# Weight pieces of a three-stage fp32 kernel: order of sums, splits and stores, and one Strassen product accumulated onto another's bank

## The chip, the cores and the metric

The kernel runs on one core of one Trainium2 chip. The metric is the device time of one execution in microseconds (us); lower is better. The kernel before takes 1481.69 us (median of three runs, 1480.85 to 1483.50).

## The reference

Three layers follow each other on 8 batches of 576 tokens with 512 features, all in fp32:

```
attn:  p_packed = softmax(p k^T / 8) v        # 8 heads, 32 packed rows
       x = softmax(q p_packed^T / 8) p_packed
moe:   xk, xr = token-shift mixes of x
       x2 = sigmoid(xr w_r) * (relu(xk w_k)^2 w_v)
moe2:  u = x2 + (token mixing of x2 through U [576x32] and V [32x576])
       out = u + relu(u w_ch1) w_ch2          # 512 -> 2048 -> 512
```

## The kernel before, in words

TensorE multiplies each fp32 operand as a high and a low part (hi, lo), three matmuls for one product of tiles. There are five engines with a program each; all walk the same list of items in order (`everything`, with `first_items`, `chunk_plan`, `b_plan`), and each executes those items that are its own. An engine that waits in one item therefore holds up all its later ones.

Part A works on four pairs of batches. A pair has three chunks and a chunk 17 slots: 8 "k" slots, 3 "r" slots and 6 "v" slots of matmuls (`SLOTS`); beside them run the attention of the next pair, and the mixes and splits of the next chunk. The last pair (kind LAST, slots 0 to 50) has no attention beside it. It is there that the weights of the last layer are prepared.

Part B (`pair_plan`) computes the last layer by Strassen's scheme: seven products instead of eight. It has 5 blocks of columns (p = 0 to 4; the first three 512 wide, the others 384), each with two groups g of hidden features. A group has a stage 1 (`m1`: 4 units i of 7 products, in the order R11, T1, T2, R21, T3, R22, T4) and a stage 2 (`m2`: 28 entries, product by product, 4 entries each). An entry is six matmuls. For an entry SyncE loads 256 KB of prepared weights into a ring of 11 slots. The products of a unit or stage lie in three banks named X, Y, Z on each of two sides. In stage 1, "ea" (ScalarE) copies R11 out of X, "ez" (ScalarE) copies T1 out of Z to `hid_z`, "eb" (VectorE) adds X and `hid_z` to `hid_b` after T2, and c11, c22, c12 (VectorE) and c21 (ScalarE) form the four results; "t" items form sums of results. In stage 2 VectorE adds 16 banks per group into `acc` (`dve_sum`, L1162), and splits each operand (`split`: L1137 on ScalarE for hi, L1143 on VectorE for lo), three entries ahead of the matmuls.

The prepared weights are made in 32 pieces ("ws" items; n = 0 to 31). Per piece: GpSimd loads four 128 x 128 tiles (`load_piece`: two DMAs for a piece of w_ch1, three for one of w_ch2; L1211 to L1217), and forms three combinations with four additions (`pool_piece`, L1223 to L1228), so that there are seven tiles; ScalarE writes their hi part (`act_piece`, L1249), VectorE their lo part (`dve_piece`, L1254), and SyncE stores the whole, 896 KB in 896 runs of 1 KB, to DRAM (`store_piece`, L1346). Pieces 0 to 19 are early: three slots of buffers, in slots 4 + 3n/2 of the last pair. Pieces 20 to 31 are late: two slots of buffers, at `LATE_SPOTS` of block 0, group 0 (six spots in stage 1, units 1 to 3, and six in stage 2, entries 3, 7, ... 23). At such a place ScalarE and VectorE both do their half, and the store stands two slots (early) or one spot (late) behind.

GpSimd's order in `pool_pieces` before, with 3 or 2 slots:

```
for n in range(first, end):
    if n + slots - 1 < end:
        if n > first:
            pool.wait_ge(piece_lo, n)      # lo part of piece n-1 done
        load_piece(pool, n + slots - 1)
    pool_piece(pool, n)
```

Of the kernel before, what the change touches and what calls it, by code (L numbers as in the profile page):

```python
# [69 lines left out]
NPROD = 7  # L70
# [137 lines left out]
BANK_OF = "XZXYXYX"  # L208
FRESH = (R11, T1, R21, R22)
CHAIN = (T2, T3, T4)  # L210


def entry(p, g, pos, i, stage):
# [7 lines left out]
SUMS = [("11", "X", j) for j in range(2)] + [("12", "Z", j) for j in range(2)] + [("22", "Z", j) for j in range(2)] \  # L221
    + [(out_, bank, j) for out_, bank in (("12", "X"), ("11", "Y"), ("22", "X"), ("12", "Y"), ("21", "X")) for j in range(2)]
# [3 lines left out]
READY = {R11: SUMS[0:2], T1: SUMS[2:6], T2: SUMS[6:8], R21: SUMS[8:10], T3: SUMS[10:12], R22: SUMS[12:14],  # L226
         T4: SUMS[14:16]}

TILES = [("11", 0), ("11", 1), ("22", 0), ("22", 1), ("12", 0), ("12", 1), ("21", 0), ("21", 1)]
LAST_SUM = {"11": "Y", "22": "X", "12": "Y", "21": "X"}  # L230


LATE_SPOTS = [(0, 1, 1), (0, 1, 5), (0, 2, 2), (0, 2, 6), (0, 3, 1), (0, 3, 5)] + [(1, 0, e) for e in range(3, 27, 4)]
# [6 lines left out]
def late_pieces(spot):  # L240


    at = LATE_SPOTS.index(spot)
    items = [("ws_split", PIECES - LATE + at)]
    if at > 0:
        items.append(("ws_store", PIECES - LATE + at - 1))
    return items


def pair_plan(p, left, turns):  # L250
# [3 lines left out]
    for g in range(NG):  # L254
# [120 lines left out]
def build(nc, q, k, v, p, mu_k, mu_r, w_k, w_v, w_r, u, vv, w1, w2, out):  # L375
# [82 lines left out]
    trio = [{"X": (2, 3, 4), "Y": (4, 2, 3), "Z": (3, 4, 2)}, {"X": (5, 6, 7), "Y": (7, 5, 6), "Z": (6, 7, 5)}]  # L458

    def role(st, side, name):  # L460
        return bank[trio[side][name][st % 3]]
# [541 lines left out]
    def pe_m1(pe, p, g, i, pos):  # L1003
# [38 lines left out]
    def act_m1(act, item, p):  # L1042
# [18 lines left out]
    def dve_m1(dve, item, p):  # L1061
# [3 lines left out]
        if kind == "eb":  # L1065
            dve.wait_ge(prod_ps, entry(p, g, T2, i, 0) + 1)
            dve.wait_ge(p5_ok, no + 1)
            nc.vector.tensor_tensor(hid_b[:, 0:w], of("X"), hid_z[:, 0:w], ALU.add).then_inc(b_ok, 1)  # L1068
        elif kind == "c11":
# [30 lines left out]
    def pe_m2(pe, p, g, pos, i):  # L1100
# [117 lines left out]

    def pool_piece(pool, n):
# [102 lines left out]
    def _(sp):  # L1322
# [15 lines left out]
        def store_piece(n):  # L1338
            slot, _ = piece_slot(n)
            product, g, i, half = piece_no(n)  # L1340
            sp.wait_ge(piece_lo, n + 1)
            if product == 0:
                to = w1_dram[NU * g + i, :, :, half, :]
            else:
                to = w2_dram[g, :, :, i, half, :].rearrange("a p n -> p a n")
            sp.dma_start(to, piece_out[slot][:, :, :, :].bitcast(F32).rearrange("p a h n -> p a (h n)")  # L1346
                         ).then_inc(piece_stored[slot], 16)

# [41 lines left out]
        def do_a(item, g, c):  # L1390
# [27 lines left out]
            elif item[0] == "ws_store":  # L1418
                store_piece(item[1])

        def do_b(item, p):
# [8 lines left out]
            elif item[0] == "ws_store":  # L1430
                store_piece(item[1])
# [120 lines left out]
    def _(act):  # L1552
# [22 lines left out]
        def do_a(item, g, c):  # L1575
# [23 lines left out]
            elif item[0] == "ws_split":  # L1599
                act_piece(act, item[1])  # L1600

        def do_b(item, p):
            if item[0] in ("ea", "ez", "relu", "c21"):
# [7 lines left out]
            elif item[0] == "ws_split":  # L1611
# [9 lines left out]
    def _(dve):  # L1621
# [18 lines left out]
        def do_a(item, g, c):  # L1640
# [22 lines left out]
            elif item[0] == "ws_split":  # L1663
                dve_piece(dve, item[1])

        def do_b(item, p):
            if item[0] in ("eb", "c11", "c22", "c12", "t"):
# [9 lines left out]
            elif item[0] == "ws_split":  # L1677
# [29 lines left out]
```

## Time and profile before

| | |
|---|---|
| median, lowest, highest of 3 runs | 1481.69, 1480.85, 1483.50 us |
| profiled execution's own time | 1482.97 us |
| its span, first to last instruction | 1480.9 us |
| TensorE matmul busy | 1333.2 us (90%) |
| VectorE, ScalarE, GpSimd busy | 976.5 (66%), 679.0 (46%), 218.4 us (15%) |
| mean granted TensorE clock | 0.967 |

The span lies 2.1 us below the execution's time. A busy TensorE is not TensorE at its peak: the matmuls' ends are modelled. The clock of a stretch is a share of full speed (2.4 GHz). On GpSimd, spans are rough. "12 <- X" behind a row says that the engine stood idle for 12 us before it, until X.

### The profile page before, as it was taken

Reading aid. Unit: us, or ns where it says so; the run is one execution under the profiler, and the core shown is the slowest. Engines: PE = TensorE matmul, PEld = TensorE weight load, DVE = VectorE, ACT = ScalarE, POOL = GpSimd, SP = SyncE. Lnnn points to the kernel's source line nnn. Section 1 sums busy time; section 2 is a strip of 40 time slices with the busy share of each in tenths; the row PEclk is TensorE's granted clock in tenths of the full one; section 3 lists DMA queues with packets and bytes.
Section 4 is the critical chain, followed back from the end, with each engine's and each line's share of the span. In section 5 each row is a group of like instructions: output and inputs, shape, how many; then the busy total and the mean of one; then the engine's idle time right before and its main releaser. Section 6 shows DMA issues by size and latency. Waiting matters only on the chain.

```text
span 1480.9 us, 21260 instructions
## 1 busy us (share of the span) xinstructions
PE 1333.2 (90%) x7592; PEld 1130.9 (76%) x7592; DVE 976.5 (66%) x1609; ACT 679.0 (46%) x1200; POOL 218.4 (15%) x294
## 2 busy tenths in 40 slices
PE   2379999999999996779978999999999999999996
PEld 1268787788878885668766878887788879899996
DVE  2767667666666655463667596857876587677766
ACT  1445464454545444344444454435444454354443
POOL 2700000000000036542354120002000010010000
PEclk9699999999999998889989999999999999999998
DMA  7744243323322036655689758875687668988986
GB/s 144 179 85 81 66 89 72 85 50 76 72 75 47 20 106 208 196 197 165 223 279 325 223 164 234 229 214 185 186 231 218 204 184 254 255 274 238 265 269 152
DMA packets 372456, 252.50 MB, mean 171 GB/s; under 512 B 249280, under 2 KB 286176, under 8 KB 372352
## 3 DMA queue, kind: packets, MB, share of 16 engines
q1 hardware_dynamic: 361056, 235.58, 56.6%
q0 software_dynamic: 4960, 13.79, 3.0%
q10 hardware_dynamic: 6336, 1.77, 0.6%
q8 instruction: 62, 1.02, 0.3%
q14 instruction: 42, 0.34, 0.1%
HBM read 201.25 MB, written 49.81 MB: 170 GB/s over the span
## 4 chain that ended last, share of the span: by engine, by line
PE 66%; DVE 13%; POOL 5%; SPq 5%; DMA 4%; ACT 4%; issue 3%; DVEq 0%; ACTq 0%; POOLq 0%
PE bank L1037 23%; PE bank L1119 17%; PE bank L779 10%; PE bank L793 8%; PE bank L758 3%; SPq L1289 3%; DVE mixed L731 2%; DVE hid_parts L1143 2%; DMA w_parts<-late_out 2%; DVE piece_out L1254 1%; DVE acc L1162 1%; PE bank L862 1%; DMA w_ring<-w_parts 1%; ACT piece_out L1249 1%; PE bank L932 1%
## 5 line engine op out<-in xcount | busy, mean ns | idle before, releaser
L1119 PE MATMUL bank<-hid_parts,w_ring 128*128 128x512 f32 (+1 forms) x1680 | 361.6, 371 | 17.1 <-DVE hid_parts L1143 7.5
L1037 PE MATMUL bank<-u_parts,w_ring 128*128 128x512 f32 (+1 forms) x1680 | 359.8, 372 | 10.4 <-DVE hid L1068 5.1
L1119 PEld LDWEIGHTS bank<-hid_parts,w_ring 128*128 128x128 f32 x1680 | 301.4, 188 | 75.8 <-issue 31.6
L1037 PEld LDWEIGHTS bank<-u_parts,w_ring 128*128 128x128 f32 x1680 | 309.0, 190 | 51.3 <-issue 12.2
L1137 ACT ACTIVATE hid_parts<-hid_raw 128x512 fp32r<-128x512 f32 (+1 forms) x280 | 164.0, 588 | 152.6 <-PE bank L1119 150.5
L1143 DVE TENSOR_TENSOR hid_parts<-hid_raw,hid_parts 128x512 fp32r<-128x512 f32 (+1 forms) x280 | 184.8, 665 | 47.5 <-ACT hid_parts L1137 43.9
L779 PE MATMUL bank<-xk_hi,wk_hi 128*128 128x384 f32 x384 | 132.8, 346 | 15.5 <-DVE xk_lo L750 8.7
L779 PE MATMUL bank<-xk_lo,wk_hi 128*128 128x384 f32 x384 | 130.3, 339 | 0.0
L779 PE MATMUL bank<-xk_hi,wk_lo 128*128 128x384 f32 x384 | 130.2, 339 | 0.0
L793 PE MATMUL bank<-wv_hi,k_hi 128*128 128x512 f32 x288 | 116.9, 406 | 1.1 <-DVE k_lo L829 1.1
L793 PE MATMUL bank<-wv_lo,k_hi 128*128 128x512 f32 x288 | 115.5, 401 | 0.0
L793 PE MATMUL bank<-wv_hi,k_lo 128*128 128x512 f32 x288 | 115.2, 400 | 0.0
L1162 DVE TENSOR_TENSOR acc<-bank,acc 128x512 f32<-128x512 f32 (+1 forms) x160 | 98.9, 629 | 7.5 <-PE bank L1119 7.4
L836 DVE TENSOR_TENSOR square<-square 128x384 f32<-128x384 f32 x96 | 54.4, 567 | 72.8 <-ACT square L813 72.5
L813 ACT ACTIVATE square<-bank 128x384 f32<-128x384 f32 x96 | 46.9, 488 | 115.7 <-PE bank L779 99.4
L1056 ACT ACTIVATE hid_raw<-hid_raw 128x512 f32<-128x512 f32 (+1 forms) x80 | 47.0, 588 | 104.3 <-DVE hid_raw L1071 85.9
L779 PEld LDWEIGHTS bank<-xk_hi,wk_hi 128*128 128x128 f32 x384 | 73.4, 191 | 24.5 <-issue 12.3
L731 DVE SCALAR_TENSOR_TENSOR mixed<-x,mu,mixed 128x384 f32<-128x384 f32 x96 | 58.4, 670 | 33.1 <-ACT mixed L718 33.0
L961 POOL TENSOR_TENSOR u_sums<-acc 128x512 f32<-128x512 f32 (+1 forms) x10 | 11.8, 1180 | 430.0 <-ACT acc L950 430.0
L779 PEld LDWEIGHTS bank<-xk_lo,wk_hi 128*128 128x128 f32 x384 | 73.4, 191 | 1.1
L779 PEld LDWEIGHTS bank<-xk_hi,wk_lo 128*128 128x128 f32 x384 | 73.4, 191 | 0.0
L793 PEld LDWEIGHTS bank<-wv_hi,k_hi 128*128 128x128 f32 x288 | 56.4, 196 | 18.7 <-issue 4.2
(155 smaller groups left out, 1883.1 us busy)
## 6 DMA issues: line engine op xcount, KB each, us to landing
w_ring<-w_parts SPq DMA_DIRECT2D x560, 256.0 KB, 3.8
w_parts<-piece_out SPq DMA_DIRECT2D x20, 896.0 KB, 4.9
w_parts<-late_out SPq DMA_DIRECT2D x12, 896.0 KB, 6.3
x_scratch<-x SPq DMA_DIRECT2D x36, 256.0 KB, 2.0
kq_parts<-in_k SPq DMA_DIRECT2D x120, 72.0 KB, 2.5
kq_parts<-in_q SPq DMA_DIRECT2D x112, 72.0 KB, 2.2
v_rows<-in_v SPq DMA_DIRECT2D x56, 128.0 KB
out_dram<-acc SPq DMA_DIRECT2D x84, 64.0 KB, 3.1
```

Source lines behind the costliest of these rows:

```text
L731: last = nc.vector.scalar_tensor_tensor(out3, segments(c, ft, 0), mu[:, which, ft:ft + 1], out3, ALU.mult, ALU.add)
L758: last = nc.tensor.matmul(bank, a, b_, start=(done == 0), stop=(done == 3 * n_terms - 1))
L779: last = nc.tensor.matmul(bank[:, 0:CHUNK], wk[a][:, ct, at * P:(at + 1) * P], xk[b_][:, ct, :], start=(ct == 0 and a == 0 and b_ == 0), s ...
L793: last = nc.tensor.matmul(bank, k2[a][:, f, at * P:(at + 1) * P], wv[b_][:, f, :], start=(f == 0 and a == 0 and b_ == 0), stop=(f == NFA - ...
L813: nc.scalar.activation(square[:, at % 2, :], bank[:, 0:CHUNK], ACT.Relu).then_inc(k_ev, 1)
L836: nc.vector.tensor_tensor(square[:, at % 2, :], square[:, at % 2, :], square[:, at % 2, :], ALU.mult).then_inc(squared, 1)
L1037: last = nc.tensor.matmul(to, wring[:, e % RW, ct, a, :], uc[:, pos, b, ct, 0:w], start=(pos in FRESH and ct == 0 and a == 0 and b == 0), ...
L1056: nc.scalar.activation(h, h, ACT.Relu).then_inc(relu_ok, 1)
L1119: last = nc.tensor.matmul(role(st, j, BANK_OF[pos])[:, 0:w], wring[:, e % RW, j, a, :], hid[:, no % RH, b, 0:w], start=(pos in FRESH and i ...
L1137: nc.scalar.activation(hid[:, no % RH, 0, 0:w], raw[:, pos, i, 0:w], ACT.Copy).then_inc(hid_hi, 1)
L1143: nc.vector.tensor_tensor(hid[:, no % RH, 1, 0:w], raw[:, pos, i, 0:w], hid[:, no % RH, 0, 0:w].bitcast(F32), ALU.subtract).then_inc(hid_l ...
L1162: nc.vector.tensor_tensor(to, role(st, j, name)[:, 0:w], to, ALU.add).then_inc(sum_ok, 1)
```

## The change

Four things change.

1. GpSimd's order for pieces: the additions of piece n come first, then the store of piece n-1 (after its lo part), then the next load. The wait on the lo part moves into the store. The last store follows the loop.
2. The store moves from SyncE's queue to GpSimd's.
3. The two halves get separate places: ScalarE's hi part at slot 4 + 7n/5, VectorE's lo part one slot later (late: one spot later). The late spots of stage 2 move from entries 3, 7, ... 23 to 3, 6, ... 18, 21 (and 24, which has no work).
4. Product R22 is accumulated onto T1's bank Z instead of a fresh Y. "eb" becomes a plain copy of X on ScalarE; c12 reads Z. X and Y swap their banks from stage to stage, Z keeps its own. Stage 2 needs 14 additions per group instead of 16 (T1's bank goes only to "22" at its own turn, and with R22 to "12").

```
-        at = 4 + 3 * n // 2
-        plan.setdefault(at, []).append(("ws_split", n))
-        plan.setdefault(at + 2, []).append(("ws_store", n))
+        at = 4 + 7 * n // 5
+        plan.setdefault(at, []).append(("ws_hi", n))
+        plan.setdefault(at + 1, []).append(("ws_lo", n))
...
-BANK_OF = "XZXYXYX"
-FRESH = (R11, T1, R21, R22)
-CHAIN = (T2, T3, T4)
+BANK_OF = "XZXYXZX"
+FRESH = (R11, T1, R21)
+CHAIN = (T2, T3, R22, T4)
...
-LATE_SPOTS = [... six of stage 1 ...] + [(1, 0, e) for e in range(3, 27, 4)]
+LATE_SPOTS = [... six of stage 1 ...] + [(1, 0, e) for e in range(3, 19, 3)] + [(1, 0, 21), (1, 0, 24)]
...
         elif pos == T1:
-            pe.wait_ge(p5_ok, no - 1)
+            pe.wait_ge(c12_ok, no - 1)
         elif pos == R21:
-            pe.wait_ge(c12_ok, no - 1)
+            pe.wait_ge(c11_ok, no - 1)
...
         elif pos == R22:
-            pe.wait_ge(c11_ok, no + 1)
+            pe.wait_ge(p5_ok, no + 1)
...
+        elif kind == "eb":                    # on ScalarE
+            act.wait_ge(prod_ps, entry(p, g, T2, i, 0) + 1)
+            ge(act, t_ok, 4 * no - 2)
+            nc.scalar.activation(hid_b[:, 0:w], role(st, side, "X")[:, 0:w], ACT.Copy).then_inc(b_ok, 1)
...
+    def store_piece(pool, n):
+        slot, _ = piece_slot(n)
+        product, g, i, half = piece_no(n)
+        pool.wait_ge(piece_lo, n + 1)
+        ...
+        pool.dma_start(to, piece_out[slot][:, :, :, :].bitcast(F32).rearrange("p a h n -> p a (h n)")
+                       ).then_inc(piece_stored[slot], 16)
...
         for n in range(first, end):
+            pool_piece(pool, n)
+            if n > first:
+                store_piece(pool, n - 1)
             if n + slots - 1 < end:
-                if n > first:
-                    pool.wait_ge(piece_lo, n)
                 load_piece(pool, n + slots - 1)
-            pool_piece(pool, n)
+        store_piece(pool, end - 1)
```

## Rows read from the trace of the kernel before

**Rows 1.** Page, part 4: the chain that ended last, by engine.

```profile
PE 66%; DVE 13%; POOL 5%; SPq 5%; DMA 4%; ACT 4%; issue 3%; DVEq 0%; ACTq 0%; POOLq 0%
```

**Rows 2.** Windows; columns: stretch, length, busy per engine, clock, DMA share, GB/s.

```profile
540.50:658.10 117.60, 85.04 (x359) 70.97 (x358) 62.13 (x80) 49.01 (x80) 68.26 (x118) 0.87 0.60 192
658.10:710.30 52.20, 48.60 (x253) 42.15 (x252) 23.55 (x36) 23.76 (x46) 11.55 (x10) 1.00 0.50 166
710.30:768.70 58.40, 49.30 (x188) 38.88 (x189) 32.74 (x46) 24.17 (x38) 26.70 (x47) 0.88 0.82 267
768.70:810.20 41.50, 36.27 (x151) 27.68 (x152) 32.85 (x46) 18.50 (x29) 20.74 (x34) 1.00 1.00 324
854.30:896.50 42.20, 40.11 (x170) 30.98 (x169) 39.84 (x60) 24.44 (x42) 8.26 (x5) 1.00 0.60 172
896.50:934.50 38.00, 38.00 (x169) 31.48 (x168) 24.05 (x36) 15.14 (x25) 0.00 (x0) 1.00 0.84 243
```

**Rows 3.** Waits, whole span: engine and line, waited for: us, times, longest.

```profile
ACT piece_out L1249 <- POOL piece_raw L1228: 57.1, 18, 4.7
...
POOL piece_raw L1211 <- DVE piece_out L1254: 32.3, 9, 13.0
```

**Rows 4.** Tiles piece_raw and piece_out: min/median/max ns, first and last start.

```profile
L1249 ACT ACTIVATE piece_out<-piece_raw x20: 937/950/957, 540.5 to 651.5; 128x896 fp32r<-128x896 f32 x20
L1254 DVE TENSOR_TENSOR piece_out<-piece_raw,piece_out x20: 1077/1093/1344, 541.5 to 653.0; 128x896 fp32r<-128x896 f32 x20
L1211 POOL DMA_DIRECT2D piece_raw<-in_moe_w_ch x12: 720/720/765, 523.7 to 641.5; - x12
L1215 POOL DMA_DIRECT2D piece_raw<-in_moe_w_ch x8: 552/553/565, 573.2 to 617.4; - x8
L1217 POOL DMA_DIRECT2D piece_raw<-in_moe_w_ch x8: 710/710/712, 574.3 to 618.5; - x8
```

**Rows 5.** Groups by line: the longest and the shortest of the four GpSimd additions; mean ns.

```profile
L1224 POOL TENSOR_TENSOR piece_raw<-piece_raw 128x128 f32<-128x128 f32 x20 | 11.5, 573 | 0.0
...
L1223 POOL TENSOR_TENSOR piece_raw<-piece_raw 128x128 f32<-128x128 f32 x20 | 10.9, 545 | 0.3
```

**Rows 6.** Timeline of ScalarE and VectorE near the last early pieces.

```profile
645.46 0.95 ACT L1249 ACTIVATE piece_out<-piece_raw 128x896 fp32r<-128x896 f32 x1 [3.34 <-POOL piece_raw L1228]
...
647.53 0.94 DVE L873 TENSOR_TENSOR x2s_lo<-x,x2s_hi 128x512 fp32r<-128x512 f32 x1
```

**Rows 7.** Timeline of GpSimd, its other DMA issues: start, us.

```profile
4.65 0.77 POOL L1471 DMA_DIRECT2D u_stage<-in_moe_U  x1
...
32.93 0.55 POOL L1480 DMA_DIRECT2D stage_x<-in_moe_w_k  x1
```

**Rows 8.** Tile late_out on ScalarE; timeline of GpSimd at the first and last late load.

```profile
L1249 ACT ACTIVATE late_out<-late_raw x12: 934/950/956, 725.4 to 804.4; 128x896 fp32r<-128x896 f32 x12
...
713.00 0.72 POOL L1212 DMA_DIRECT2D late_raw<-in_moe_w_ch  x1
...
716.28 0.45 POOL L1223 TENSOR_TENSOR late_raw<-late_raw 128x128 f32<-128x128 f32 x1 [1.11 <-DMA late_raw<-in_moe_w_ch]
...
795.33 0.71 POOL L1217 DMA_DIRECT2D late_raw<-in_moe_w_ch  x1
...
800.50 0.92 POOL L1223 TENSOR_TENSOR late_raw<-late_raw 128x128 f32<-128x128 f32 x1 [2.11 <-DMA late_raw<-in_moe_w_ch]
```

**Rows 9.** DMA issues: KB each, median us from issue to landing.

```profile
w_parts<-piece_out SPq DMA_DIRECT2D x20, 896.0 KB, 4.9
w_parts<-late_out SPq DMA_DIRECT2D x12, 896.0 KB, 6.3
```

**Rows 10.** Timeline of TensorE where part B begins.

```profile
710.33 4.42 PE L1037 MATMUL bank<-u_parts,w_ring 128*128 128x512 f32 x12 [1.82 <-DVE x L847]
```

**Rows 11.** Groups by line: the accumulations of stage 2 and "ea".

```profile
L1162 DVE TENSOR_TENSOR acc<-bank,acc 128x512 f32<-128x512 f32 (+1 forms) x160 | 98.9, 629 | 7.5 <-PE bank L1119 7.4
...
L1047 ACT ACTIVATE hid_raw<-bank 128x512 f32<-128x512 f32 (+1 forms) x40 | 22.3, 556 | 56.3 <-PE bank L1037 56.3
```

More of the change, by code:

```diff
@@ L218 @@
 NENTRY = NPROD * NU * 2 * NG * NB
-SUMS = [("11", "X", j) for j in range(2)] + [("12", "Z", j) for j in range(2)] + [("22", "Z", j) for j in range(2)] \
-    + [(out_, bank, j) for out_, bank in (("12", "X"), ("11", "Y"), ("22", "X"), ("12", "Y"), ("21", "X")) for j in range(2)]
+SUMS = [(out_, bank, j) for out_, bank in (("11", "X"), ("22", "Z"), ("12", "X"), ("11", "Y"), ("22", "X"), ("12", "Z"),
+                                           ("21", "X")) for j in range(2)]
 SUM_AT = {one: i for i, one in enumerate(SUMS)}
 NSUM = len(SUMS)
-READY = {R11: SUMS[0:2], T1: SUMS[2:6], T2: SUMS[6:8], R21: SUMS[8:10], T3: SUMS[10:12], R22: SUMS[12:14],
-         T4: SUMS[14:16]}
+READY = {pos: SUMS[2 * pos:2 * pos + 2] for pos in range(NPROD)}
 TILES = [("11", 0), ("11", 1), ("22", 0), ("22", 1), ("12", 0), ("12", 1), ("21", 0), ("21", 1)]
-LAST_SUM = {"11": "Y", "22": "X", "12": "Y", "21": "X"}
-LATE_SPOTS = [(0, 1, 1), (0, 1, 5), (0, 2, 2), (0, 2, 6), (0, 3, 1), (0, 3, 5)] + [(1, 0, e) for e in range(3, 27, 4)]
+LAST_SUM = {"11": "Y", "22": "X", "12": "Z", "21": "X"}
+LATE_SPOTS = [(0, 1, 1), (0, 1, 5), (0, 2, 2), (0, 2, 6), (0, 3, 1), (0, 3, 5)] + [(1, 0, e) for e in range(3, 19, 3)] + [(1, 0, 21), (1, 0, 24)]
 U_SPOTS = [(0, 1), (0, 4), (1, 1), (1, 4), (2, 5), (3, 1), (3, 3), (3, 5)]
@@ L243, in late_pieces @@
     at = LATE_SPOTS.index(spot)
-    items = [("ws_split", PIECES - LATE + at)]
-    if at > 0:
-        items.append(("ws_store", PIECES - LATE + at - 1))
+    items = []
+    for kind, after in (("ws_lo", 1), ("ws_hi", 0)):
+        if 0 <= at - after < LATE:
+            items.append((kind, PIECES - LATE + at - after))
     return items
@@ L455, in build @@
     u_bank = bank[0:2]
-    trio = [{"X": (2, 3, 4), "Y": (4, 2, 3), "Z": (3, 4, 2)}, {"X": (5, 6, 7), "Y": (7, 5, 6), "Z": (6, 7, 5)}]
+    trio = [{"X": (2, 4), "Y": (4, 2), "Z": (3, 3)}, {"X": (7, 5), "Y": (5, 7), "Z": (6, 6)}]
     def role(st, side, name):
-        return bank[trio[side][name][st % 3]]
+        return bank[trio[side][name][st % 2]]
     const_in, zeroed = sem("const_in"), sem("zeroed")
@@ L1012, in pe_m1 @@
             if st > 0:
-                last = {R11: ("22", "Z"), T1: ("12", "Y"), R21: ("21", "X")}[pos]
+                last = {R11: ("11", "Y"), T1: ("12", "Z"), R21: ("21", "X")}[pos]
                 pe.wait_ge(sum_ok, sum_no(p, g, 0) - NSUM + SUM_AT[last + (side,)] + 1)
-            elif (pos, i) == (R21, 1):
+            elif (pos, i) == (R11, 1):
                 pe.wait_ge(g_hi, B)
@@ L1064, in dve_m1 @@
         of = lambda name: role(st, side, name)[:, 0:w]
[L1065 to L1069, printed above, removed]
+        if kind == "c11":
             dve.wait_ge(prod_ps, entry(p, g, R21, i, 0) + 1)
@@ L1081, in dve_m1 @@
             dve.wait_ge(b_ok, no + 1)
-            nc.vector.tensor_tensor(hid_b[:, 0:w], of("Y"), hid_b[:, 0:w], ALU.add).then_inc(c12_ok, 1)
+            nc.vector.tensor_tensor(hid_b[:, 0:w], of("Z"), hid_b[:, 0:w], ALU.add).then_inc(c12_ok, 1)
         elif kind == "t":
@@ L1108, in pe_m2 @@
             if pos == R11:
-                pe.wait_ge(p5_ok, final)
+                pe.wait_ge(c11_ok, final)
             elif pos == T1:
@@ L1114, in pe_m2 @@
             else:
-                before = {T2: R11, T3: T2, R22: R21, T4: T3}[pos]
-                pe.wait_ge(sum_ok, base + SUM_AT[READY[before][-1]] + 1)
+                read = {T2: R11, T3: T2, R22: T1, T4: T3}[pos]
+                pe.wait_ge(sum_ok, base + SUM_AT[READY[read][-1]] + 1)
         for j in range(2):
@@ L1217, in load_piece @@
             pool.dma_start(r[:, 4:8:3, :], cols(fb)).then_inc(piece_in[slot], 16)
+    def store_piece(pool, n):
+        slot, _ = piece_slot(n)
+        product, g, i, half = piece_no(n)
+        pool.wait_ge(piece_lo, n + 1)
+        if product == 0:
+            to = w1_dram[NU * g + i, :, :, half, :]
+        else:
+            to = w2_dram[g, :, :, i, half, :].rearrange("a p n -> p a n")
+        pool.dma_start(to, piece_out[slot][:, :, :, :].bitcast(F32).rearrange("p a h n -> p a (h n)")
+                       ).then_inc(piece_stored[slot], 16)
     def pool_piece(pool, n):
@@ L1336, in first @@
                     load_z(sp, 0, i)
[L1338 to L1347, printed above, removed]
         def load_ring(e):
@@ L1662, in do_a @@
                 dve_us(dve, 0, item[2])
-            elif item[0] == "ws_split":
+            elif item[0] == "ws_lo":
                 dve_piece(dve, item[1])
         def do_b(item, p):
-            if item[0] in ("eb", "c11", "c22", "c12", "t"):
+            if item[0] in ("c11", "c22", "c12", "t"):
                 dve_m1(dve, item, p)
```

14 lines of the change are left out of this document (4 added, 10 removed).

## The prediction

> **What bounds the kernel now.** I read the chain of waits first: TensorE holds 66% of it [rows 1], so time can come or go only where TensorE stops. Then I cut the span into stages and compared each with an undisturbed one. A stage of part B at 512 columns takes 38.0 us when nothing stops TensorE [rows 2], that is 1.36 us for each of 28 entries. Against that, the stages that prepare weights are long. The last pair's slots 4 to 33 (540.5 to 658.1) take 117.6 us with TensorE busy 85 us; the first stage of part B 58.4 us, the second 41.5 us. So weight preparation costs some 32 us in the early pieces and 20 + 3.5 us in the late ones. Outside it, the stage from 854.3 takes 42.2 us, with VectorE busy 39.84 us of it.
>
> In the early part the limit is a loop through three engines. The waits say that ScalarE waited 18 times out of 20 for GpSimd's additions, and that GpSimd's next load waited for VectorE's lo part [rows 3]. The loop is: issue of the load, 2 x 0.72 us (w_ch1) or two of 0.55 and one of 0.71 = 1.8 us (w_ch2); four additions of 0.55 to 0.57 us, 2.15 us together as they overlap a little; hi 0.95 us; lo 1.09 us [rows 4, 5]. That is 5.6 or 6.0 us; from the first hi (540.5) to piece 17's (645.46) it was 6.17 us a piece [rows 4, 6], so some 0.3 us goes into handoffs.
>
> **Part 1, early pieces: a gain.** The loop is opened: while ScalarE and VectorE split piece n, GpSimd stores n-1, loads n+2, adds n+1. What is left is GpSimd's own work: additions 2.15, load 1.44 or 1.8, and the store's issue S, which it now pays. No row shows GpSimd issuing 896 runs. Rows for fewer: 128 runs 0.55 us, 256 runs 0.72 us, 512 runs 0.77 us [rows 4, 7]. Going on from the first two (0.17 us per 128) gives 1.57 us; going on from the last two gives 0.92 us. Bounds: 0.8 and 1.6; I take S = 1.2, between them.
>
> The Trainium skill, "DMA: Bandwidth & Descriptors", section "Anatomy of one DMA — SWDGE (gpsimd) path", says many descriptors can be emitted before the cost per descriptor shows. Going from 256 to 512 runs for 0.05 us agrees, going from 128 to 256 for 0.17 us does not; by the rule S would be 0.8, and that case is the first rival below.
>
> Piece 0's lo ended at 541.5 + 1.1 and now comes a slot of about 2.1 us later, at 544.7; handoff 0.3, store 1.2, load 1.44 and additions 2.15 put the end of piece 2's additions at 549.8. From there to piece 18 are 16 intervals, eight of 1.2 + 1.44 + 2.2 and eight of 1.2 + 1.8 + 2.2: 80.3 us. In the slots with a mix, VectorE has four more operations ahead of the lo part, and GpSimd's store waits for it about 1 us; three times, 3 us. Piece 18 ends at 633.1. Before, the last chunk began 12.7 us after the end of piece 17's additions (645.4): hi, lo, then x2s_lo at 647.53 [rows 6], two g matmuls and two v slots. After, the same matmuls stand behind piece 18's hi and an x2s split, 12.2 us, and the chunk begins at 645.3. Gain: 658.1 - 645.3 = 12.8 us. (S = 0.8 gives 17, as the lo part then limits more; S = 1.6 gives 8.5.) The hi part of a piece needs its output slot stored: three pieces, 15 us, against 4.9 us to land [rows 9]; no cost. The freed SyncE gains nothing: its store waits were not on TensorE's path. The last chunk itself (52.2 us) keeps its length.
>
> **Part 2, late pieces: a loss.** Here there are two slots, and the new order has a consequence. Load n+1 goes into the slot of piece n-1, and so stands behind store n-1; the next thing GpSimd does is the additions of n+1, which wait for this very load. Before, load n+1 was issued first, and the additions of n ran beside its flight: only the first and the last late load show a wait [rows 8]. Now the loop is: S, load 1.8, the flight x from the end of issue, additions 2.2. For x: the first late load took 716.28 - 713.72 = 2.6 us with little traffic, the last 800.50 - 796.04 = 4.5 us at a DMA share of 1.0 [rows 8, 2]. I take 3.6, between: TensorE slower means less ring traffic, but 896 KB of store have just been put ahead. Loop: 1.2 + 1.8 + 3.6 + 2.2 = 8.8 us a piece, where it was (804.4 - 725.4)/11 = 7.2 us [rows 8]. The lo part (4.5 us after the hi's release) is in time, and so is the slot's store (6.3 us to land [rows 9]).
>
> The same page, section "Two DMAs through the same engine are not ordered", says that descriptors within one queue start in order: the load's would begin after the store's. No run here shows a store on GpSimd's queue. By the 6.3 us of the late store plus one for the load, x would be some 4.5, and the loss that of the second rival.
>
> In time from the start of part B: piece 20's lo stands at R22 of unit 1, the 13th entry: 4.4 us for the first two [rows 10], 11 x 1.36, g matmuls 0.6, c12 0.7 and the lo 1.1 make 21.8, with a handoff 22.3; store, load (1.44), flight and additions put piece 22 at 30.6. Nine loops later piece 31's additions end at 30.6 + 79.2 = 109.8. ScalarE, in order, cannot split for the matmuls until it has written the hi part, so TensorE gets three entries (4.1 us) per loop in stage 2, and similar stalls of 5 to 9 us in units 3 on. Piece 31's hi stands at entry 18, before the split of entry 21: hi 1.0, split 1.4, entries 21 to 27 9.6 us: stage 2 ends at 121.8. Before it ended at 810.2 - 710.3 = 99.9. Loss: 21.9 us. The denser spots (every third entry) take 5 entries off the end, already in this sum. TensorE idles half of each loop, and a start after idling is slow: 12 matmuls took 4.42 us at 710.33 where 2.73 are usual [rows 10]. I add 1.5 us for one such start at the end.
>
> **Part 3, banks: a small gain.** Per unit VectorE loses eb; ScalarE gains a copy, 0.56 us [rows 11], 40 times, 22 us beside TensorE: T3 waits for it, but has R21's 1.36 us before it, and the late hi stands behind eb in the first spots, so eb is not held by it in units 1 and 2; in unit 3 it is, inside the stalls counted. R22 no longer waits for c11: no gain, TensorE ran gapless there (38.0 us). T1 now waits for c12 two units back: no cost. In stage 2 two accumulations of 0.62 us go per group [rows 11]. They matter where VectorE is full: group 1's second stages, 42.2 us for 38.0, in blocks 0, 1 and 3; 3 x 1.2 = 3.6 us, I take 3.5. If nothing of it reaches TensorE it is 0; if the whole 4.2 us goes in four stages, 16. The end of the kernel keeps its order.
>
> **Sum.** 1482.97 - 12.8 + 21.9 + 1.5 - 3.5 = 1490.1 for a profiled execution. That one lies 1.3 us above the median of the runs, so 1488.8: I forecast 1489.
>
> **Rivals.**
> - Faster: GpSimd is cheap. S = 0.8 and x = 2.8. For it: 512 runs for 0.77 us, and the 2.6 us flight. Against it: 256 runs cost 0.17 us more than 128, and the loads of w_ch1 in the same shape as the store. Early -17; late loop 7.6, piece 22 at 29.4, end at 109.8, +9.9; start +1; banks -3.5: -9.6, 1472. It decides from a late loop of about 7.9 us down: there both parts cancel.
> - Much slower: the store delays the load in its own queue. x = 4.5: loop 9.7, piece 22 at 31.5, end at 130.8, +30.9; total +16, 1498. With S = 1.6 and x = 5 loop 10.6, end 139.8, +39.9, early only -8.5: +29, 1511. For it: the last load's 4.5 us without any store ahead. Against: that was at DMA share 1.0.
> - The banks are worth more: VectorE was 94% busy in 42.2 us, and all of 4.2 us goes in four stages: -16 instead of -3.5, 1477. Against: only 1.2 us of VectorE is taken there, and its waits return at the next split.
> - The change does not reorder: GpSimd ends up waiting for the lo part each time since it comes a slot later. Early gain 5 instead of 12.8, 1497.
>
> **Numbers.** Forecast (1480 to 1495) 0.45, cheap GpSimd 0.22, queue 0.17, banks 0.08, late lo 0.08. Measurement tells 0.2%, 3 us, from no change. Faster gets 0.30 (cheap GpSimd, most of banks), same 0.13 (the low edge of the forecast), slower 0.57. The range from 1470 to 1506 leaves out the ends of the rivals on both sides.
>
> **What would show it.** Right: early hi's 5.0 to 5.3 us apart (they were 6.17), GpSimd never idle there; late hi's 8 to 9.5 us apart with GpSimd's additions waiting for the load, and TensorE idle before stage 2's splits; the store's issue near 1.2 us; the stage from 854 near 41 us. Wrong: a store's issue under 0.9 or over 1.6 us; late additions that don't wait; hi's spaced by something that is not GpSimd.

## The result, and the profile after

The changed kernel took 1504.93 us (median of 4 runs, 1500.01 to 1508.23) against 1481.73 us for the kernel before: a ratio of 1.0152, interval 1.0122 to 1.0183. It is 1.5% slower. The forecast was 1489 us in a range of 1470 to 1506, so the sign and the range held, and the size was 16 us short. The profiled execution took 1505.95 us with a span of 1503.3 us; the span grew by 22.4 us.

Windows of the changed kernel, in the columns of [rows 2]: the early pieces, the last chunk of part A, the first two stages of part B, group 1's second stage of block 0 and the next stage, and last group 1's first stage of block 3.

```profile
543.40:653.00 109.60, 84.00 (x353) 70.04 (x352) 64.94 (x80) 48.12 (x79) 89.17 (x134) 0.86 0.66 214
653.00:704.90 51.90, 49.67 (x258) 43.13 (x257) 24.21 (x37) 24.36 (x47) 11.69 (x11) 1.00 0.47 149
704.90:760.90 56.00, 43.19 (x170) 34.55 (x171) 24.48 (x35) 20.91 (x34) 22.77 (x41) 0.88 0.76 248
760.90:831.70 70.80, 47.97 (x170) 36.65 (x169) 35.06 (x51) 22.35 (x36) 32.23 (x52) 0.83 0.74 230
875.80:917.30 41.50, 39.79 (x170) 30.94 (x169) 39.13 (x57) 24.34 (x42) 8.28 (x5) 1.00 0.61 174
917.30:955.40 38.10, 38.10 (x170) 31.55 (x169) 21.30 (x32) 17.56 (x29) 0.00 (x0) 1.00 0.85 238
1303.60:1342.10 38.50, 34.55 (x200) 33.81 (x200) 14.20 (x27) 17.14 (x37) 3.05 (x3) 0.96 0.84 264
```

The early window is 8.0 us shorter than its counterpart in [rows 2]. The two stages that hold the late pieces took 126.8 us, where [rows 2] have 58.4 + 41.5 = 99.9, and TensorE's busy time in them grew by 5.6 us only (91.2 for 85.6, with a granted clock of 0.83 to 0.88 of the 2.4 GHz level). The rest of the growth is waiting. Stage by stage the span divides so:

| stretch | before | after | difference |
|---|---|---|---|
| up to GpSimd's first early load (code unchanged) | 523.7 | 526.6 | +2.9 |
| from there to the start of part B | 186.6 | 178.3 | -8.3 |
| first two stages of part B (late pieces) | 99.8 | 126.6 | +26.8 |
| group 1's second stages, blocks 0 to 3 | 157.1 | 154.9 | -2.2 |
| group 1's first stage, block 3 | 33.5 | 39.6 | +6.1 |
| group 0's second stages, blocks 1 to 4 | 143.9 | 142.9 | -1.0 |
| after the last stage | 12.1 | 10.4 | -1.7 |

The rest is within 0.3 us a stage. 126.6 and 99.8 run from the first matmul of one stage to the first of the next; the windows above are cut 0.1 to 0.2 us wider. The first line is no effect: in twelve profiled executions, one of each kernel of this study, this moment lay between 523.7 and 528.5 us.

The chain that ended last, by engine and then the head of its lines:

```profile
PE 67%; DVE 11%; POOL 7%; DMA 6%; SPq 4%; issue 3%; ACT 2%; DVEq 0%; ACTq 0%; POOLq 0%
PE bank L1035 22%; PE bank L1117 18%; PE bank L777 11%; PE bank L791 8%; DMA late_raw<-in_moe_w_ch 3%; PE bank L756 3%; SPq L1300 3%; DVE mixed L729 2%; POOL w_parts L1226 1%; DVE hid_parts L1141 1%; PE bank L860 1%; PE bank L930 1%; SPq L1314 1%; ACT mixed L716 1%; DMA w_ring<-w_parts 1%
```

Beside [rows 1], GpSimd goes from 5 to 7% and DMA from 4 to 6%, and the new member has a name: the late load's flight, 3% of the span. The waits say the same, first in the early and then in the late loop:

```profile
ACT late_out L1260 <- POOL late_raw L1238: 58.0, 10, 7.6
ACT piece_out L1260 <- POOL piece_raw L1238: 55.8, 18, 5.8
POOL late_raw L1233 <- DMA late_raw<-in_moe_w_ch: 51.1, 12, 6.6
...
POOL w_parts L1226 <- DVE piece_out L1265: 19.0, 4, 11.7
```

Before, only the first and last of the late loads shown in [rows 8] made GpSimd wait, 1.1 and 2.1 us. Now each does, 51.1 / 12 = 4.3 us on average. GpSimd's timeline shows one turn of the new late loop:

```profile
800.66 1.02 POOL L1226 DMA_DIRECT2D w_parts<-late_out  x1
801.68 0.58 POOL L1213 DMA_DIRECT2D late_raw<-in_moe_w_ch  x1
802.25 0.55 POOL L1214 DMA_DIRECT2D late_raw<-in_moe_w_ch  x1
802.79 0.74 POOL L1215 DMA_DIRECT2D late_raw<-in_moe_w_ch  x1
806.75 0.45 POOL L1233 TENSOR_TENSOR late_raw<-late_raw 128x128 f32<-128x128 f32 x1 [3.22 <-DMA late_raw<-in_moe_w_ch]
...
808.52 1.02 POOL L1226 DMA_DIRECT2D w_parts<-late_out  x1
```

Store, load, 3.2 us of nothing, additions, store: GpSimd waits for the load it has just issued. ScalarE waits for the additions, and TensorE for both:

```profile
808.61 0.95 ACT L1260 ACTIVATE late_out<-late_raw 128x896 fp32r<-128x896 f32 x1 [5.35 <-POOL late_raw L1238]
809.47 1.65 ACT L1135 ACTIVATE hid_parts<-hid_raw 128x512 fp32r<-128x512 f32 x3
```
```profile
803.09 6.19 PE L1117 MATMUL bank<-hid_parts,w_ring 128*128 128x512 f32 x18 [5.84 <-DVE hid_parts L1141]
```

Tiles of the changed kernel, in the columns of [rows 4]: hi parts and stores, early and late.

```profile
L1260 ACT ACTIVATE piece_out<-piece_raw x20: 944/950/957, 543.4 to 646.6; 128x896 fp32r<-128x896 f32 x20
L1226 POOL DMA_DIRECT2D w_parts<-piece_out x20: 947/968/1019, 547.6 to 652.2; - x20
L1260 ACT ACTIVATE late_out<-late_raw x12: 937/949/952, 718.4 to 817.6; 128x896 fp32r<-128x896 f32 x12
L1226 POOL DMA_DIRECT2D w_parts<-late_out x12: 953/1017/1024, 725.4 to 822.9; - x12
```

The late hi parts span 99.2 us for 11 steps, 9.0 us each, where [rows 8] give 7.2. The store's issue, which no row of before showed, has rows of 0.95 to 1.02 us. Rows on GpSimd can overlap: with a piece of w_ch1 the next row begins 0.77 to 0.79 us after the store's, with a piece of w_ch2 (as at 800.66 above) 1.01 to 1.02 us after it.

### The profile page after: what moved, and what is told of

It reads as the page before. It is cut to its first block, busy times and chain, and to the rows that moved or that the text cites. A ratio compares the mean times of both kernels' runs of the same rounds, so it can differ in the third digit from the quotient of the medians.

```text
span 1503.3 us, 21219 instructions
## 1 busy us (share of the span) xinstructions
PE 1341.8 (89%) x7592; PEld 1138.4 (76%) x7592; DVE 945.2 (63%) x1549; ACT 699.6 (47%) x1240; POOL 248.6 (17%) x326
## 3 DMA queue, kind: packets, MB, share of 16 engines
q10 hardware_dynamic: 6336, 1.77, 0.5%
## 4 chain that ended last, share of the span: by engine, by line
PE 67%; DVE 11%; POOL 7%; DMA 6%; SPq 4%; issue 3%; ACT 2%; DVEq 0%; ACTq 0%; POOLq 0%
PE bank L1035 22%; PE bank L1117 18%; PE bank L777 11%; PE bank L791 8%; DMA late_raw<-in_moe_w_ch 3%; PE bank L756 3%; SPq L1300 3%; DVE mixed L729 2%; POOL w_parts L1226 1%; DVE hid_parts L1141 1%; PE bank L860 1%; PE bank L930 1%; SPq L1314 1%; ACT mixed L716 1%; DMA w_ring<-w_parts 1%
## 5 line engine op out<-in xcount | busy, mean ns | idle before, releaser
L1117 PE MATMUL bank<-hid_parts,w_ring 128*128 128x512 f32 (+1 forms) x1680 | 367.0, 376 | 32.9 <-DVE hid_parts L1141 25.1
L1117 PEld LDWEIGHTS bank<-hid_parts,w_ring 128*128 128x128 f32 x1680 | 307.6, 191 | 90.8 <-issue 44.2
L1035 PE MATMUL bank<-u_parts,w_ring 128*128 128x512 f32 (+1 forms) x1680 | 359.5, 372 | 18.6 <-ACT hid_raw L1045 10.3
L791 PE MATMUL bank<-wv_hi,k_lo 128*128 128x512 f32 x288 | 115.6, 401 | 0.0
L1069 DVE TENSOR_TENSOR hid_raw<-bank,hid_raw 128x512 f32<-128x512 f32 (+1 forms) x40 | 25.5, 638 | 112.7 <-PE bank L1035 112.7
L1160 DVE TENSOR_TENSOR acc<-bank,acc 128x512 f32<-128x512 f32 (+1 forms) x140 | 86.5, 629 | 7.2 <-PE bank L1117 6.9
L959 POOL TENSOR_TENSOR u_sums<-acc 128x512 f32<-128x512 f32 (+1 forms) x10 | 11.7, 1178 | 440.5 <-ACT acc L948 440.5
```

Source lines behind the costliest of these rows:

```text
L791: last = nc.tensor.matmul(bank, k2[a][:, f, at * P:(at + 1) * P], wv[b_][:, f, :], start=(f == 0 and a == 0 and b_ == 0), stop=(f == NFA - ...
L1035: last = nc.tensor.matmul(to, wring[:, e % RW, ct, a, :], uc[:, pos, b, ct, 0:w], start=(pos in FRESH and ct == 0 and a == 0 and b == 0), ...
L1117: last = nc.tensor.matmul(role(st, j, BANK_OF[pos])[:, 0:w], wring[:, e % RW, j, a, :], hid[:, no % RH, b, 0:w], start=(pos in FRESH and i ...
L1160: nc.vector.tensor_tensor(to, role(st, j, name)[:, 0:w], to, ALU.add).then_inc(sum_ok, 1)
```

## The experiments

Each ratio is to the kernel before, run on the same chip beside it (its median was 1486.11, 1485.67 or 1484.53 us). "Stages" means the first two stages of part B in the profiled execution: 99.8 us before, 126.6 after.

**b_banks: the fourth part alone.** The kernel before with BANK_OF, FRESH, CHAIN, the 14 additions and "eb" as in the change, and its pieces left as they were.

```
-BANK_OF = "XZXYXYX"
+BANK_OF = "XZXYXZX"
...
+        elif kind == "eb":                    # act_m1
+            nc.scalar.activation(hid_b[:, 0:w], role(st, side, "X")[:, 0:w], ACT.Copy).then_inc(b_ok, 1)
```

> The kernel before with part 4 of the change alone (R22 accumulated onto T1's bank, eb a copy on ScalarE, 14 accumulations). Theory A (banks gain only what two accumulations are worth on VectorE, and lose in block 3, where eb stands on ScalarE behind the copy of u that waits for stores of the output): group 1's second stages 41.5 instead of 42.1 us in blocks 0 and 1, 39.6 instead of 40.2 in block 2; in block 3 group 1's first stage 3 to 5 us longer with one idle of TensorE of about 3.5 us that ends with eb; the last stage about 1.5 us shorter. Together 1478 to 1484, nearly no change. Rival B (the longer first stage of block 3 in the changed kernel came from shifted DMA traffic of its longer late part): no such idle here, 1476 to 1478.

Measured 1489.61 us, 1.0030 (1.0007 to 1.0052): a small loss where 3.5 us of gain had been summed in the prediction, and above the 1478 to 1484 expected here. The pieces are innocent of it: their stages took 99.7 us. The gain is there (group 1's second stages 41.5 for 42.1 us, the tail 10.3 for 12.1) and smaller than what block 3 gives back: its group 1 first stage took 39.3 us for 33.5. The places are those of Theory A, the price in block 3 above its 3 to 5 us.

**a_late_order: the late pieces' order undone.** The changed kernel; with two slots, the store and the load come ahead of the additions again.

```
         for n in range(first, end):
-            pool_piece(pool, n)
+            if slots > 2:
+                pool_piece(pool, n)
             ... store n-1, load n+1 ...
+            if slots == 2:
+                pool_piece(pool, n)
```

> The changed kernel with GpSimd's order undone for the late pieces only: wait for the lo part of n-1, store n-1, load n+1, then the additions of n, so that the load flies beside the additions. Theory A (the late loss is a loop of dependences, and the lo part one spot later belongs to it as much as the order does): the loop becomes additions 2.0, hi 0.95, the way to the next spot and the lo part 4.0, store 1.0, load 1.9, handoffs 0.2, 10.0 us a piece against 9.0: hi parts about 10 us apart, 1510 to 1515. Rival B (the order alone makes the loss, by exposing the load's flight): hi parts about 7 us apart, 1483 to 1488.

1520.46 us, 1.0244 (1.0199 to 1.0289): slower still, and above the 1510 to 1515 expected; stages 144.2 us. The waits for the load are gone but for 0.8 us, and one for the lo part took their place (71.6 us in 11 waits):

```profile
808.61 1.02 POOL L1226 DMA_DIRECT2D w_parts<-late_out  x1 [5.45 <-DVE late_out L1268]
...
819.35 1.02 POOL L1226 DMA_DIRECT2D w_parts<-late_out  x1 [6.05 <-DVE late_out L1268]
```

The lo part stands one spot, three entries of TensorE, behind the hi. Ahead of the additions, the store that waits for it closes a loop additions, hi, lo one spot later, store, load, additions; the hi parts came 10.4 us apart. Order and placement belong together: the order can't be put back alone. The placement alone, with two buffers and the new order, was not run.

**a_late_both: order undone and the late halves at one spot.** As a_late_order, and

```
-    for kind, after in (("ws_lo", 1), ("ws_hi", 0)):
+    for kind, after in (("ws_hi", 0), ("ws_lo", 0)):
```

> The changed kernel with the late pieces as they were in two respects: both halves at one spot, and GpSimd's load ahead of the additions (wait for the lo part of n-1, store n-1, load n+1, additions of n); the stores stay on GpSimd's queue, the spots stay dense. Theory A (order and place of the lo part are one loop, and only both together undo it): loop of lo part end, store 1.0, load 1.9, additions 2.0, hi 0.95, lo 1.1, handoffs 0.2: 7.2 us a piece, against 10.2 measured with the order alone undone; the first two stages of part B 107 to 112 us, ratio to the kernel before 0.998 to 1.003. Rival B (the late loss is the queue of the stores): over 9 us a piece.

1484.98 us, 0.9997 (0.9984 to 1.0010), stages 106.3 us; the expectation had 0.998 to 1.003 and 107 to 112 us. The tile and one turn of GpSimd:

```profile
L1263 ACT ACTIVATE late_out<-late_raw x12: 947/951/955, 720.0 to 800.4; 128x896 fp32r<-128x896 f32 x12
```
```profile
774.96 1.02 POOL L1226 DMA_DIRECT2D w_parts<-late_out  x1 [2.58 <-DVE late_out L1268]
775.98 0.58 POOL L1213 DMA_DIRECT2D late_raw<-in_moe_w_ch  x1
...
777.84 0.47 POOL L1233 TENSOR_TENSOR late_raw<-late_raw 128x128 f32<-128x128 f32 x1
```

The additions hardly wait for a load (4.0 us in two waits), the hi parts are 7.3 us apart, near the 7.2 of [rows 8], and most of the loss is gone. So the late loop is its cause.

**a_raw3: a third late input buffer.** The changed kernel; the raw tile of a late piece is n mod 3, so load n+2 goes out and each load flies beside a whole turn.

```
+        piece_raw.append(sb("late_raw2", [P, NPROD + 1, P], scope=early))
...
-        pool_pieces(pool, PIECES - LATE, PIECES, 2)
+        pool_pieces(pool, PIECES - LATE, PIECES, 3)
```

> The changed kernel with a third buffer for the raw tiles of the late pieces, so that a load has one more piece of time before its additions (the additions still come first, the stores stay on GpSimd's queue, the halves stay apart). Theory A (the exposed flight of the load is the late loss): additions no longer wait for a load; the loop is limited by GpSimd's own 5.0 us and by the output slot (lo 5.0 us after the hi, store 6.0 us to land, for two pieces: 5.6 us); hi parts 5.6 to 6.2 us apart instead of 9.0, the two stages of block 0, group 0 about 100 us instead of 126.8, in all 1475 to 1481. Rival B (the store ahead of the load in GpSimd's queue and its 1 us of issue make the loss): the flight stays 6 us behind each store, hi parts still 7.5 us or more apart, over 1490.

1479.58 us, 0.9960 (0.9940 to 0.9980), stages 102.8 us. Waits of its late stretch:

```profile
ACT late_out L1267 <- DMA w_parts<-late_out: 27.7, 8, 4.9
...
POOL late_raw L1240 <- DMA late_raw<-in_moe_w_ch: 4.8, 3, 1.8
```

A third input buffer, with the order, the halves and the store's queue as changed, takes the load's flight off the loop and turns the change from 1.5% slower to 0.4% faster. The time is the one expected, the hi parts are not: they are 7.0 us apart for 5.6 to 6.2. The new end of the loop is the output buffer: a store lands in 7.0 us (median), and the hi part two pieces on waits for it.

**a_sp_store: the store on SyncE's queue.** The changed kernel; SyncE issues the store at the lo part's place, GpSimd does additions, wait for lo n-1, load.

```
             pool_piece(pool, n)
-            if n > first:
-                store_piece(pool, n - 1)
             if n + slots - 1 < end:
+                if n > first:
+                    pool.wait_ge(piece_lo, n)
                 load_piece(pool, n + slots - 1)
...
+            elif item[0] == "ws_lo":          # SyncE, parts A and B
+                store_piece(sp, item[1])
```

> The changed kernel with the stores of the pieces back on SyncE's queue, each at the place of its lo part; GpSimd's order stays (additions, wait for the lo part, load). Theory A (the flight is exposed by the order, whatever queue the store is in): the late loop loses only the store's issue of 1.0 us and what of the flight came from the store ahead; with flights of 2.6 to 4.5 us it is 1.9 + 3.6 + 2.0, 7.5 to 8.5 us a piece against 9.0; the early part loses 1.0 us a piece; 1488 to 1498. Rival B (the queue is the cause): late loop 6 us, 1475 to 1482.

1482.87 us, 0.9987 (0.9964 to 1.0011): below the 1488 to 1498 expected. The late loop is 8.0 us, as expected. Beside the trace of the changed kernel the stretch up to part B is 9.9 us shorter (168.4 for 178.3), the stages 11.0 (115.6 for 126.6) and group 1's first stage of block 3 2.4 (37.2 for 39.6); the expectation had put all of it together at 7 to 17 us. The late load's wait tells of the queue:

```profile
POOL late_raw L1233 <- DMA late_raw<-in_moe_w_ch: 47.6, 12, 5.8
```

With no store ahead of it in its queue the load still makes GpSimd wait 4.0 us a piece, against 4.3 (3.9 against 4.2 over the last nine pieces). So nearly all of the wait comes without a store in the load's queue; what the store costs here is its issue, 1.0 us a turn (9.0 to 8.0).

**a_lo_same: the early lo part in the slot of its hi.**

```
-        plan.setdefault(at + 1, []).append(("ws_lo", n))
+        plan.setdefault(at, []).append(("ws_lo", n))
```

> The changed kernel with the lo part of the early pieces in the slot of the hi part (the late ones stay apart). Theory A (the early gain fell short because GpSimd's store waits for a lo part that stands a slot later: 11.7 us at piece 0 and then 2.8, 2.8 and 1.7 us): those waits go, part B begins 2 to 5 us earlier than at 704.9, 1500 to 1503 where the changed kernel takes 1505 (ratio to the kernel before 1.010 to 1.013). Rival B (GpSimd's own work, with additions stretched to 2.5 us and more, is the limit, and a VectorE that stands waiting for the hi part delays TensorE's slots): part B begins within 1 us of 704.9, or later.

1495.69 us, 1.0071 (1.0046 to 1.0097): more gained than the 1.010 to 1.013 expected. Its last early hi comes 9.9 us earlier, and the stretch to part B takes 168.8 us for 178.3. GpSimd's waits for an early lo part fall from 19.0 to 10.3 us:

```profile
L1260 ACT ACTIVATE piece_out<-piece_raw x20: 943/952/957, 543.4 to 636.7; 128x896 fp32r<-128x896 f32 x20
```

**a_eb_dve: "eb" as a copy on VectorE.** The changed kernel, its banks kept.

```
-            nc.scalar.activation(hid_b[:, 0:w], role(st, side, "X")[:, 0:w], ACT.Copy).then_inc(b_ok, 1)
+            nc.vector.tensor_copy(hid_b[:, 0:w], of("X")).then_inc(b_ok, 1)
```

> The changed kernel with eb as a plain copy on VectorE instead of ScalarE (it waits for ez as in the kernel before). Theory A (block 3's first stage of group 1 takes 39.6 us because eb stands on ScalarE behind the copy of u, which there waits for the stores of the output of block 1): that stage 33.5 us as before, the other stages of part B unchanged within 0.3 us, 1499 on a chip where the changed kernel takes 1505 and the kernel before 1482 (ratio to the kernel before 1.011). Rival B (the wait of the copy of u stops TensorE anyway, by u's bank or by c21 behind it): the stage stays at 38 us or more.

1502.90 us, 1.0109 (1.0084 to 1.0134) where 1.011 was expected, and block 3's group 1 first stage is 34.0 us, not 39.6. In the seven kernels with the new banks and "eb" on ScalarE this stage took 36.7 to 39.7 us, in the four with "eb" on VectorE 33.7 to 34.5, in the kernel before 33.5. ScalarE in the changed kernel at that stage:

```profile
1305.44 0.49 ACT L1049 ACTIVATE hid_z<-bank 128x384 f32<-128x384 f32 x1 [1.30 <-PE bank L1035]
1310.52 0.49 ACT L948 ACTIVATE acc<-bank 128x384 f32<-128x384 f32 x1 [4.59 <-DMA out_dram<-acc]
1310.91 0.48 ACT L1053 ACTIVATE hid<-bank 128x384 f32<-128x384 f32 x1
```

TensorE there:

```profile
1305.77 2.29 PE L1035 MATMUL bank<-u_parts,w_ring 128*128 128x384 f32 x12
1311.54 1.69 PE L1035 MATMUL bank<-u_parts,w_ring 128*128 128x384 f32 x6 [3.47 <-ACT hid L1053]
```

L948, the copy of u into acc, waits 4.59 us until the last block's output has left it. "eb" (L1053), new on this engine, stands behind it though it needs nothing of it, and T3 waits for "eb". That idle time of 3.5 us is not the whole 6.1: TensorE also waited 0.5 us for a ring load, and its same matmuls were busy 2.1 us longer (35.6 for 33.5), at a granted clock of 0.96 in this stage for 1.00 before. The kernel before and this experiment have the same wait of the u copy:

```profile
1290.34 0.49 ACT L950 ACTIVATE acc<-bank 128x384 f32<-128x384 f32 x1 [4.12 <-DMA out_dram<-acc]
```
```profile
1307.73 0.49 ACT L948 ACTIVATE acc<-bank 128x384 f32<-128x384 f32 x1 [4.25 <-DMA out_dram<-acc]
```

Neither has TensorE behind it. So the wait is old and its victim new. b_banks had the same stall, before its T3:

```profile
1298.01 2.26 PE L1036 MATMUL bank<-u_parts,w_ring 128*128 128x384 f32 x6 [2.79 <-ACT hid L1054]
```

**c_three, c_four, c_five: the repairs together.** c_three is a_raw3, a_sp_store and a_eb_dve in one; c_four adds the late halves at one spot, c_five the early halves in one slot. Their edits are those shown.

> Three repairs on the changed kernel: a third raw buffer for late pieces, stores on SyncE's queue at the place of the lo part, eb on VectorE. If the three causes are independent their gains add: early part as with the stores on SyncE (part B begins at about 692), first two stages of part B at most the 102.8 us of the third buffer alone, block 3's stage 33.5: 1464 to 1470 against 1482, ratio 0.985 to 0.992. If the queue of the stores matters for the landing (7.0 us with the third buffer against 5.3 on SyncE), the first two stages come to 95 us, and the ratio to 0.982.

> The three repairs, and both halves of a late piece at one spot. With three raw buffers the limit of the late pieces was the output slot (hi, way to the next spot, lo, store landed: 14 us for two pieces). With the lo part right behind the hi part it is 1.0 + 1.1 + 0.2 + 5.5 to 6.5, 8 to 9 us for two pieces, near TensorE's 4.1 us a piece: the first two stages of part B 82 to 90 us, ratio to the kernel before 0.972 to 0.982. If instead VectorE's queue becomes the limit (1.1 us more ahead of the splits at each spot), they stay over 95 us.

> The best kernel so far (third raw buffer, stores on SyncE's queue, eb on VectorE, late halves together; 0.978 of the kernel before) with the early halves in one slot as well. Theory A: GpSimd's load then waits less for the lo part (5.5 us in two waits with the stores on SyncE), 2 to 4 us faster than that kernel, ratio 0.975 to 0.977. Rival B: GpSimd is the limit and VectorE's wait for the hi part costs TensorE: ratio 0.978 to 0.981.

| kernel | median us | ratio | interval | stages | first early load to part B |
|---|---|---|---|---|---|
| c_three | 1459.01 | 0.9818 | 0.9796 to 0.9840 | 95.4 | 168.2 |
| c_four | 1452.92 | 0.9780 | 0.9761 to 0.9800 | 89.3 | 168.3 |
| c_five | 1447.29 | 0.9744 | 0.9718 to 0.9770 | 90.4 | 161.6 |

All three are faster than both kernels; c_five, the best, by 2.6% against the one before. The three gains don't add up: from 1.0152, a_raw3 takes 0.0192, a_sp_store 0.0165 and a_eb_dve 0.0043, which would give 0.975, and c_three is at 0.982. The traces show two places where they overlap. Moving the store shortened the stages by 11.0 us in a_sp_store, but by 7.4 on top of the third buffer (95.4 for a_raw3's 102.8). And group 1's first stage of block 3 gives 5.9 us in c_three, where a_sp_store and a_eb_dve show 2.4 and 5.6. The expectation's second case, 95 us and 0.982, is what came; whether the queue or the shorter issue makes the store land sooner (6.4 us for a_raw3's 7.0) is not separated. c_four came inside its 0.972 to 0.982, c_five just below its 0.975 to 0.977. In c_four the halves together free the output buffer earlier; in place of c_three's 27.1 us ScalarE waits

```profile
ACT late_out L1266 <- DMA w_parts<-late_out: 8.1, 4, 2.7
```

c_five's stretch up to part B is 6.7 us shorter than c_four's, where a_lo_same's was 9.5 us shorter than the changed kernel's. Their intervals overlap a little, and they ran on different occasions, so that last step is less sure than the others. No run undid the new order of the early pieces alone, so what it brings without the store and the separate halves is not isolated.

## Why the prediction was right, and where its size failed

**Early pieces: the mechanism right, the gain mis-sized.** Forecast 12.8 us, measured 8.3, or 5.4 against the clock time of part B's start. GpSimd's own work was right in sum with two errors in it. From piece 2's store to piece 18's (551.8 to 641.7) it was busy 79.5 us, forecast 80.3. The store's issue held it for less than the 1.2 us assumed, 0.78 us with w_ch1 and 1.02 with w_ch2, and the additions took longer: the four of a piece 2.55 us together on average for pieces 3 to 18, where the same pieces took 2.17 before and 2.15 to 2.2 were forecast. The forecast had put the additions of n+1 beside the splitting of n and kept their old price. In the trace, all 12 additions over 0.9 us of the changed kernel's pieces ran beside VectorE's lo part of a piece, where the kernel before has two such additions. One of them:

```profile
611.04 1.65 DVE L1265 TENSOR_TENSOR piece_out<-piece_raw,piece_out 128x896 fp32r<-128x896 f32 x1
```
```profile
611.68 1.32 POOL L1234 TENSOR_TENSOR piece_raw<-piece_raw 128x128 f32<-128x128 f32 x1
```

What failed in the gain was "GpSimd's store waits for it about 1 us; three times, 3 us". GpSimd was idle 10.3 us in that stretch, 7.3 of them in three waits for the lo part where 3 were forecast, as here:

```profile
564.67 0.97 POOL L1226 DMA_DIRECT2D w_parts<-piece_out  x1 [2.77 <-DVE piece_out L1265]
```

The rival that the late lo part eats the gain (0.08) held in part: a_lo_same shows its price, 9.5 us. But "GpSimd ends up waiting for the lo part each time" is not what happened; it did so four times in 20, the first for 11.7 us as the loop filled.

**Late pieces: the step right, 21.9 and 1.5 us forecast and 26.8 measured.** The additions wait for the load just issued, as forecast. The loop was 9.0 us for 8.8, but not by the terms given. Forecast: flight 3.6 and 5.2 of GpSimd's own work (store 1.2, load 1.8, additions 2.2). Measured over the nine turns from piece 22's additions to piece 31's: 4.2 us of waiting for the load on average (3.2 to 5.6), 4.8 of own work; in the turn at 800.66 the store took 1.02, the load 1.85 and the additions 1.77 us. The wait is near the 4.5 us which the rival of the slow queue had taken, while its cause, the store ahead in the queue, is refuted by a_sp_store: 3.9 us without one. The rule of the Trainium skill, "DMA: Bandwidth & Descriptors", section "Two DMAs through the same engine are not ordered", on descriptors that start in order within a queue, explains at most those 0.3 us. What the prediction made of the rule of the Trainium skill, "DMA: Bandwidth & Descriptors", section "Anatomy of one DMA — SWDGE (gpsimd) path", that many descriptors can be emitted before their cost shows, was 0.8 us for the store's issue. By the starts of the rows that holds for the pieces of w_ch1 (0.77 to 0.79 us) and not for those of w_ch2 (1.01 to 1.02 us), with the same 896 runs.

The whole of 26.8 us comes out of three terms. The last hi part stands 112.7 us after the start of part B, before 94.1 [rows 8, 2]: 18.6 us from the slower loop. From there to the end of the second stage it was 13.9 us, before 5.7: the denser spots put the last piece five entries earlier in the order, and 5 x 1.36 = 6.8 us of TensorE's work now come behind it. a_late_both bears this out: its loop is near that of before, its last hi part comes at 93.9 us, and 12.5 us follow. No kernel had the old spots with the new order, so the 6.8 us are worked out and not isolated. The other 1.4 us are the slow start that the forecast had put at 1.5: after a wait of 4.65 us TensorE's last 44 recorded matmuls of the stage took 11.6 us, where 1.36 us for six gives 10.0. The forecast held all of these terms; its last hi part came 2.9 us too early (109.8 for 112.7), most of it in the loop.

**Banks: the gain about right, its sum of the wrong sign.** The gain forecast was 3 x 1.2 us and at its ends 0 and 16. It named blocks 0, 1 and 3 as stages of 42.2 us; the trace of before has 42.1 us in blocks 0 and 1, 40.2 in block 2 and 32.7 in the narrower block 3. TensorE got 0.6 us in three and 0.4 us in one of these four stages, 1.0 us in group 0's, and 1.7 us at the end of the kernel, 4.9 us in all. That the total is near 3.5 is partly luck, since the forecast had said the end keeps its order. The 1.7 us lie in no addition: VectorE's last work ends 2.3 us behind TensorE's in both kernels, but SyncE's issues of the last 28 stores stretch over 16.0 us before and 14.4 after. The kernels with the new banks all have it (10.3 to 10.4 us behind TensorE's last matmul for 12.1) but c_five, which has 11.5; why is not known. Against it stand 6.1 us in block 3 that no part of the prediction had. The step that failed is "ScalarE gains a copy, 0.56 us [rows 11], 40 times, 22 us beside TensorE: T3 waits for it, but has R21's 1.36 us before it". It priced the copy by its duration and looked ahead of it only for the late hi part. What counts is all that stands in the queue ahead of it, and the u copy there waits for a store. The 4.12 us wait was in the trace of before, harmless as nothing urgent followed. With the slower matmuls behind the wait it came to the 6.1 us. The rival that the banks are worth 16 us fell.

**The rivals and the sum.** Cheap GpSimd fell on its flight of 2.8 us. The terms of the forecast for a profiled execution, -12.8 + 21.9 + 1.5 - 3.5 = +7.1 us, became -8.3 + 26.8 + 6.1 - 4.9 = +19.7, and the 2.9 us of unchanged code make it +22.6, against 22.4 in the span. Of the 12.6 us that were missing, 6.1 are the stage with the wait behind the u copy, 4.5 the early pieces, 3.4 the late ones, less 1.4 from the banks. Of the signs that the prediction named, the late hi parts 8 to 9.5 us apart, the additions that wait for the load and the stage of 41 us came (9.0, 4.2, 41.5); the early hi parts came 5.4 us apart for 5.0 to 5.3, and GpSimd was not "never idle there". The late pieces carried the sign; the other errors fell nearly all on one side, and the range held them only just.

## What to carry to other kernels

Ask of every new order in how many buffers it runs: with two, computing before the next load means waiting for that load in full (4.3 us a turn here), and a third buffer turned the same order into a gain; but putting such an order back can be worse, if the consumer's place was moved with it. A small operation moved to another in-order engine takes over every wait that stands ahead of it there: look in the trace of before for waits on that engine that hurt nobody yet. And where an engine's own work sets a loop, a transfer issued on it costs its issue in each turn (0.8 to 1.0 us here). Work that is moved beside another engine's can also take longer than it did alone: the four additions, 2.17 us before, took 2.55.

## What the runs showed of the hardware

- Issuing a DMA from GpSimd took 0.55 us for 128 runs, 0.72 for 256 and 0.77 for 512 [rows 4, 7]. The store of 896 runs has rows of 0.95 to 1.02 us, but from its start to that of the next row it was 0.77 to 0.79 us for the w_ch1 pieces and 1.01 to 1.02 for the w_ch2 ones: the number of runs is not all that counts. SyncE took 0.37 us to issue a late store in c_three, 0.44 in the kernel before:

```profile
L1233 SPq DMA_DIRECT2D w_parts<-late_out x12: 370/371/570, 714.1 to 782.4; - x12
```

- GpSimd's addition of 128x128 f32 took 0.45 us at best and up to 1.37 us, same instruction and shape. The 12 over 0.9 us in the changed kernel all ran beside the lo part, VectorE's subtraction of two operands in SBUF (1.08 to 1.65 us); in the kernel before 10 took 0.91 to 1.19 us, and each of them too had such a VectorE operation beside it. No run sets the two apart on purpose, so this is how they coincide.

```profile
622.29 1.37 POOL L1233 TENSOR_TENSOR piece_raw<-piece_raw 128x128 f32<-128x128 f32 x1
```

- The same 896 KB late store took from 5.3 us (a_sp_store) to 8.0 us (c_five) to land, medians of 12. The two kernels whose late pieces followed each other fastest, every 5.7 and 5.8 us, have the longest, 7.9 and 8.0; those between 6.4 and 10.4 us apart have 5.3 to 7.0, in no clear order.
